# Moving the product of denominator and high part from VectorE to GpSimd, with the whole denominator in one VectorE operation and a new order of calls

### What does this kernel compute?

```python
out = einsum('hk,bskhg->bshg', softmax(weight), x_unf)       # 7 taps, 8 heads
x = (sigmoid(x @ w_gate) * (x @ w_val)) @ w_out              # 192 -> 1536 -> 192
h = x @ w_in                                                 # 192 -> 2048
P = a[0] + a[1]*h + a[2]*h**2 + a[3]*h**3
Q = 1.0 + abs(b[0])*abs(h) + abs(b[1])*h**2
out = (P / (Q + 1e-06)) @ w_out2                             # 2048 -> 192
```

### What does the change do?

The product of denominator and high part is done by GpSimd as a plain multiplication. For that the denominator in SBUF has to be whole, with its constant 1 + 1e-6, which before was added by the product and by the logarithm. The square now takes the root of |b1| as its scale, so that the PSUM bank holds |b1| h^2, and the one VectorE operation of the denominator adds the bank, the constant and the magnitude. The root is found once near the start, by 11 operations of VectorE on 128x1 tiles. The six calls in the drain that raised the denominator by its constant on ScalarE are gone. The product of the last pair stays on VectorE. The calls of all engines stand in another order.

```diff
     def square(i, w, p):
-        nc.scalar.activation(h, h, ACT.Square).then_inc(square_done, 1)
+        if isinstance(count, int) and count == 1:
+            act.wait_ge(root_step, ROOT_STEPS)
+        nc.scalar.activation(h, h, ACT.Square, scale=root_b[:]).then_inc(square_done, 1)
     def log(i, w, p):
-        nc.scalar.activation(ring(seed, j), ring(denom, j), ACT.Ln,
-                             bias=1.0 + RATIONAL_EPS).then_inc(log_done, 1)
-    def raise_denominator(i, w, p):
-        act.wait_ge(denom_done, count)
-        nc.scalar.activation(den, den, ACT.Identity, bias=1.0 + RATIONAL_EPS).then_inc(raised_done, 1)
-    def log_raised(i, w, p):
-        act.wait_ge(raised_done, whole(j // 2))
-        nc.scalar.activation(ring(seed, j), ring(denom, j), ACT.Ln).then_inc(log_done, 1)
+        nc.scalar.activation(ring(seed, j), ring(denom, j), ACT.Ln).then_inc(log_done, 1)
...
     # GpSimd
+    def product(i, w, p):
+        pool.wait_ge(frac_high_done, parted(count))
+        den = ring(denom, j)
+        nc.gpsimd.tensor_tensor(den, den, ring(frac_high, j, 2, HIGH_RING).bitcast(F32),
+                                ALU.mult).then_inc(product_done, 1)
     def chunk(i):
         split_gated(i - 1, 2, 2)
+        product(i - 1, 2, 0)
         low_fraction(i - 1, 2, 0)
+        product(i - 1, 2, 1)
         low_fraction(i - 1, 2, 1)
         split_gated(i - 1, 3, 0)
         split_gated(i - 1, 3, 1)
         split_gated(i - 1, 3, 2)
         split_x0_main(i)
+        product(i - 1, 3, 0)
+        product(i - 1, 3, 1)
         low_fraction(i - 1, 3, 0)
         low_fraction(i - 1, 3, 1)
         split_gated(i, 0, 0)
         split_gated(i, 0, 1)
         split_gated(i, 0, 2)
+        product(i, 0, 0)
+        product(i, 0, 1)
         low_fraction(i, 0, 0)
+        split_gated(i, 1, 0)
         low_fraction(i, 0, 1)
-        split_gated(i, 1, 0)
         split_gated(i, 1, 1)
+        product(i, 1, 0)
         split_gated(i, 1, 2)
+        product(i, 1, 1)
         low_fraction(i, 1, 0)
         low_fraction(i, 1, 1)
         split_gated(i, 2, 0)
...
     # VectorE
     def denominator(i, w, p):
-        nc.vector.scalar_tensor_tensor(den, pair_banks(i, w, p), abs_b[:, 1:2], ring(seed, j),
-                                       ALU.mult, ALU.add).then_inc(denom_done, 1)
+        nc.vector.scalar_tensor_tensor(den, ring(seed, j), 1.0 + RATIONAL_EPS, pair_banks(i, w, p),
+                                       ALU.add, ALU.add).then_inc(denom_done, 1)
-    def product(i, w, p):
-        dve.wait_ge(frac_high_done, parted(count))
-        nc.vector.scalar_tensor_tensor(den, den, 1.0 + RATIONAL_EPS,
-                                       ring(frac_high, j, 2, HIGH_RING).bitcast(F32),
-                                       ALU.add, ALU.mult).then_inc(product_done, 1)
+    def last_product(i, w, p):
+        dve.wait_ge(frac_high_done, parted(count))
+        nc.vector.tensor_tensor(den, den, ring(frac_high, j, 2, HIGH_RING).bitcast(F32),
+                                ALU.mult).then_inc(last_product_done, 1)
+    def root_denominator():
+        b = abs_b[:, 1:2]
+        dve.wait_ge(soft_act, 2)
+        nc.vector.tensor_single_scalar(root_work[:].bitcast(U32), b.bitcast(U32), 1,
+                                       ALU.logical_shift_right).then_inc(root_step, 1)
+        nc.vector.tensor_single_scalar(root_b[:].bitcast(U32), root_work[:].bitcast(U32), ROOT_GUESS,
+                                       ALU.add).then_inc(root_step, 1)
+        for n in range(ROOT_ROUNDS):          # 3 rounds of Newton
+            nc.vector.reciprocal(root_work[:], root_b[:]).then_inc(root_step, 1)
+            nc.vector.scalar_tensor_tensor(root_work[:], root_work[:], b, root_b[:],
+                                           ALU.mult, ALU.add).then_inc(root_step, 1)
+            nc.vector.tensor_scalar(root_b[:], root_work[:], 0.5, None, ALU.mult).then_inc(root_step, 1)
```

The new order, shown on VectorE's calls in the first half of a looped chunk:

```diff
     def chunk(i):
         cubic(i, 0, 1)
         denominator(i, 0, 0)
-        product(i - 1, 3, 0)
+        conv_tap(i + 1, 0)
         denominator(i, 0, 1)
+        split_x1_main(i)
+        sum_x1_tail(i)
         rest(i - 1, 3, 0)
-        sum_x1_tail(i)
-        split_x1_main(i)
+        split_x1_tail(i)
         gate(i, 0, 0)
-        split_x1_tail(i)
         gate(i, 0, 1)
-        product(i - 1, 3, 1)
+        rest(i - 1, 3, 1)
         gate(i, 0, 2)
-        rest(i - 1, 3, 1)
         high_fraction(i, 0, 0)
-        conv_tap(i + 1, 0)
+        conv_tap(i + 1, 1)
         quadratic(i, 1, 0)
         cubic(i, 1, 0)
         quadratic(i, 1, 1)
+        cubic(i, 1, 1)
         denominator(i, 1, 0)
-        cubic(i, 1, 1)
         high_fraction(i, 0, 1)
         denominator(i, 1, 1)
-        product(i, 0, 0)
-        conv_tap(i + 1, 1)
         rest(i, 0, 0)
-        product(i, 0, 1)
         gate(i, 1, 0)
+        rest(i, 0, 1)
```

More of the change, by code:

```diff
@@ L9 @@
 F32R = mybir.dt.float32r
+U32 = mybir.dt.uint32
 ALU = mybir.AluOpType
@@ L35 @@
 WARM_UPS = 5
+ROOT_ROUNDS = 3
+ROOT_STEPS = 2 + 3 * ROOT_ROUNDS
+ROOT_GUESS = 0x1FBD1DF5
 UP_TILES = H_TILES + 2 * G_TILES
@@ L575, in _ @@
             down_gated(0, 0, 0)
+            up_gate(0, 2, 0)
+            up_gate(0, 2, 1)
             down_gated(0, 0, 1)
[L577 to L579 removed]
             up_gate(0, 2, 2)
             up_val(0, 2, 0)
+            down_gated(0, 0, 2)
             down_gated(0, 1, 0)
             up_val(0, 2, 1)
+            down_gated(0, 1, 1)
             up_val(0, 2, 2)
[L585 removed]
             up_gate(0, 3, 0)
[L587 removed]
+            up_gate(0, 0, 2)
             down_gated(0, 1, 2)
[L589 removed]
             up_val(0, 3, 0)
             up_val(0, 3, 1)
+            up_gate(0, 3, 1)
             down_gated(0, 2, 0)
+            up_gate(0, 3, 2)
             up_val(0, 3, 2)
@@ L770, in round_x0_tail @@
                 if is_chunk(i):
+                    if isinstance(i, int) and i == 0:
+                        act.wait_ge(tail0_copied, 4)
                     after(act, tail_in, 64 * i)
@@ L892, in exp @@
                     nc.scalar.activation(ring(seed, j), ring(seed, j), ACT.Exp, scale=-1.0).then_inc(seed_done, 1)
+            load_piece(act, "val", 1)
+            sigmoid_table()
+            load_piece(act, "out1", 0)
             round_weights("gate", 0)
-            load_piece(act, "val", 1)
-            load_piece(act, "out1", 0)
+            double_first_tail(act, nc.scalar.copy, 0)
+            round_x0_main(0)
             round_weights("val", 0)
[L898 to L902, removed]
             round_x0_tail(0)
@@ L933, in _ @@
             round_gated(0, 2, 2)
+            round_weights_main("out2", 0)
             sigmoid(0, 3, 1)
-            round_weights_main("out2", 0)
+            round_weights_tail("out2", 0)
+            round_gated(0, 3, 0)
             sigmoid(0, 3, 2)
-            round_gated(0, 3, 0)
+            round_x0_main(1)
             round_x0_tail(1)
-            round_x0_main(1)
             round_gated(0, 3, 1)
             round_gated(0, 3, 2)
-            round_weights_tail("out2", 0)
+            sigmoid(1, 0, 0)
             copy_x1_part(1)
+            sigmoid(1, 0, 1)
             round_x1_main(1)
-            sigmoid(1, 0, 0)
             round_x1_tail(1)
-            sigmoid(1, 0, 1)
-            sigmoid(1, 0, 2)
             round_gated(1, 0, 0)
             round_gated(1, 0, 1)
+            sigmoid(1, 0, 2)
             round_gated(1, 0, 2)
+            magnitude(1, 1, 0)
             slope(1, 1, 0)
-            magnitude(1, 1, 0)
             sigmoid(1, 1, 0)
@@ L957, in _ @@
             square(1, 1, 0)
+            log_table()
+            log(1, 1, 0)
             round_gated(1, 1, 0)
+            slope(1, 1, 1)
             magnitude(1, 1, 1)
-            slope(1, 1, 1)
             slope(1, 2, 0)
@@ L975, in _ @@
             sigmoid(1, 2, 2)
-            round_gated(1, 2, 0)
             log_table()
             log(1, 2, 0)
+            exp(1, 2, 0)
+            round_gated(1, 2, 0)
+            slope(1, 2, 1)
+            magnitude(1, 2, 1)
             round_gated(1, 2, 1)
-            exp(1, 2, 0)
-            magnitude(1, 2, 1)
-            slope(1, 2, 1)
+            slope(1, 3, 0)
             magnitude(1, 3, 0)
-            slope(1, 3, 0)
             square(1, 2, 1)
@@ L1001, in chunk @@
                 log(i - 1, 3, 1)
+                round_gated(i - 1, 3, 0)
                 exp(i - 1, 3, 0)
-                round_gated(i - 1, 3, 0)
                 exp(i - 1, 3, 1)
+                magnitude(i, 0, 0)
+                slope(i, 0, 0)
                 round_gated(i - 1, 3, 1)
+                slope(i, 0, 1)
+                magnitude(i, 0, 1)
+                round_gated(i - 1, 3, 2)
                 round_x0_tail(i)
[L1007 to L1011, removed]
                 round_x0_main(i)
@@ L1082, in _ @@
             sigmoid(chunks - 1, 3, 2)
-            round_gated(chunks - 1, 3, 0)
             log_table()
```

(139 more changed lines are left out.)

135 lines of the change are left out of this document (64 added, 71 removed).

### Where does the old version spend its time?

How to read it: one execution, slowest core, us unless ns; L and a number is a source line. 1 busy time by engine, 2 the same in 40 slices (tenths; PEclk the granted TensorE clock), 3 DMA queues, 4 the chain that set the end, 5 groups by cost and what they waited for, 6 DMA issues and landing times. The chain is left out here.

```text
span 1296.8 us, 16898 instructions
## 1 busy us (share of the span) xinstructions
PE 1249.4 (96%) x5452; PEld 1011.5 (78%) x5452; DVE 1240.6 (96%) x1188; ACT 1101.5 (85%) x1281; POOL 656.2 (51%) x340
## 2 busy tenths in 40 slices
PE   8989999999999999999999999999999999999888
PEld 6777788887878878888887878888888887878642
DVE  7879999999999999999999999999999999999997
ACT  6588888988988988898988988888898988989784
POOL 2525455455455546455555455545455545554442
PEclk9999999999999999999999999999999999999899
DMA  9000000000100000000000100000000000000100
GB/s 230 23 1 21 1 13 21 10 24 0 33 0 12 21 8 25 0 16 17 12 21 0 33 0 12 21 8 25 0 18 14 12 21 0 20 1 13 37 13 12
DMA packets 17592, 24.84 MB, mean 19 GB/s; under 512 B 2336, under 2 KB 11680, under 8 KB 17568
## 3 DMA queue, kind: packets, MB, share of 16 engines
q1 hardware_dynamic: 15648, 22.47, 6.2%
q10 hardware_dynamic: 1920, 2.07, 0.7%
HBM read 14.31 MB, written 6.29 MB: 16 GB/s over the span
## 5 line engine op out<-in xcount | busy, mean ns | idle before, releaser
L1180 POOL TENSOR_TENSOR frac_low<-denom,seed 128x1024 fp32r<-128x1024 f32 x121 | 357.5, 2955 | 521.0 <-DVE denom L1434 521.0
L1171 POOL TENSOR_TENSOR gated_low<-gated,gated_high 128x512 fp32r<-128x512 f32 x192 | 263.0, 1386 | 75.0 <-ACT gated_high L821 75.0
L419 PE MATMUL up_ps<-x_high,up_high 128*128 128x512 f32 x637 | 253.5, 398 | 22.4 <-DVE denom L1361 9.3
L420 PE MATMUL up_ps<-x_high,up_low 128*128 128x512 f32 x637 | 241.9, 380 | 0.0
L421 PE MATMUL up_ps<-x_low,up_high 128*128 128x512 f32 x637 | 241.9, 380 | 0.0
L422 PE MATMUL up_ps<-x_tail_high,up_tail 128*128 128x512 f32 x637 | 241.9, 380 | 0.0
L423 PE MATMUL up_ps<-x_tail_low,up_tail 128*128 128x512 f32 x637 | 241.7, 379 | 0.0
L832 ACT ACTIVATE seed<-up_ps,coef 128x1024 f32<-128x1024 f32 x128 | 142.2, 1111 | 50.3 <-POOL frac_low L1180 30.0
L419 PEld LDWEIGHTS up_ps<-x_high,up_high 128*128 128x128 f32 x637 | 120.3, 189 | 79.3 <-DVE denom L1361 41.6
L1371 DVE TENSOR_TENSOR numer<-up_ps,numer 128x1024 f32<-128x1024 f32 x128 | 156.1, 1219 | 24.2 <-ACT seed L832 18.8
L859 ACT ACTIVATE up_ps<-up_ps 128x1024 f32<-128x1024 f32 x128 | 129.3, 1010 | 56.6 <-DVE numer L1379 51.2
(11 more groups left out here) (117 smaller groups left out, 2303.1 us busy)
## 6 DMA issues: line engine op xcount, KB each, us to landing
x_raw<-x_chunks SPq DMA_DIRECT2D x16, 393.0 KB, 3.1
out_chunks<-out_main SPq DMA_DIRECT2D x16, 256.0 KB, 2.0
tail_twice<-conv SPq DMA_DIRECT2D x60, 64.0 KB, 2.0
out_chunks<-tail_part SPq DMA_DIRECT2D x16, 128.0 KB, 2.3
numer<-w_out SPq DMA_DIRECT2D x1, 1536.0 KB, 9.5
seed<-w_out ACTq DMA_DIRECT2D x1, 1152.0 KB, 13.6
denom<-w_in SPq DMA_DIRECT2D x2, 512.0 KB, 4.7
gated<-w_out SPq DMA_DIRECT2D x4, 192.0 KB, 3.0
```

The source lines that it names most:

```text
L419: nc.tensor.matmul(acc, up_high[:, cols], alternate(x["high"][:]), start=True, stop=False)
L420: nc.tensor.matmul(acc, up_low[:, cols], alternate(x["high"][:]), start=False, stop=False)
L1171: nc.gpsimd.tensor_tensor(gated_low[:, b], gated[:, b], gated_high[:, b], ALU.subtract).then_inc(gated_low_done, 1)
L1180: nc.gpsimd.tensor_tensor(ring(frac_low, j, 2, LOW_RING), ring(denom, j), ring(seed, j), ALU.mult).then_inc(frac_low_done, 1)
```

### How fast was the old version?

| | before |
|---|---|
| time, median of 3 runs | 1298.38 us (1297.99 to 1298.49) |
| time of the profiled execution | 1298.82 us |
| its span | 1296.8 us |
| TensorE matmul busy | 1249.4 us (96%), 5452 matmuls |
| VectorE busy | 1240.6 us (96%), 1188 instructions |
| ScalarE busy | 1101.5 us (85%), 1281 instructions |
| GpSimd busy | 656.2 us (51%), 340 instructions |
| mean granted TensorE clock | 0.997 |

### Did it help?

The edit cost 8.0% of the run time.

| | before | after |
|---|---|---|
| time, median | 1298.43 us | 1402.45 us (1401.53 to 1402.88) |
| ratio | | 1.0801, 95% interval 1.0782 to 1.0819 |
| span of the profiled execution | 1296.8 us | 1399.5 us |
| TensorE matmul busy | 1249.4 us | 1257.6 us |
| VectorE busy, instructions | 1240.6 us, 1188 | 1330.1 us, 1078 |

What follows compares the result with a forecast made beforehand. VectorE was taken as fullest before the change, TensorE as setting the pace after it. Winning back 2.6 us in each of about 14 chunks gave 37 us, the drain 5: 1298.4 - 37 - 5 = 1256 us, range 1236 to 1284.

Steps and rivals of the forecast that it cites:

- What bounds the kernel: Steady part: VectorE fullest at 196.3 of 200 us, TensorE 5% waits; after the change TensorE sets the pace at 73.4 us.
- What the change removes and adds: Per chunk: 8 products, 10.1 us, leave VectorE; GpSimd gets some 22 us, reaching 63 us; ScalarE stays at 68 us.
- What VectorE is left with: Per chunk of 340 matmuls: VectorE falls from 75.9 to about 66 us, under TensorE's 73.4 us.
- The term for the slowing: Per chunk: a busier GpSimd perhaps slows VectorE from about 66 to 68 us.
- The order of calls: No size of its own; calls queueing in fixed orders was one reason to win back only 2.6 of 3.9 us a chunk.
- The other side's reason: Longer chain through GpSimd adds 0.5 us more TensorE waiting in each of 64 windows: about 1330 us; chance of slower 0.08.
- The drain: End of the kernel, VectorE busy 46.8 of 50 us: fewer products and six fewer ScalarE operations give about 5 us.

### Why was the prediction wrong?

The prediction was 1256 us (1236 to 1284), with 0.89 for faster; measured were 1402.45 us against 1298.43 us.

**The main cause.** VectorE operations that read two tensors from SBUF stand still while GpSimd reads SBUF, and the profile counts that as their busy time. In the changed kernel 180 of 390 such operations stood still, 252 us in all, against 62 of 511 and 27 us before. Stand-still is here what such an operation took beyond its undisturbed length (1.28 us for a high fraction, 1.01 us for a tap), and own work is VectorE's busy time less stand-still. The balance of the profiled spans in us:

| kernel | span | own work of VectorE | stand-still | idle |
|---|---|---|---|---|
| before | 1297 | 1214 | 27 | 56 |
| changed | 1399 | 1078 | 252 | 69 |
| changed, product on VectorE | 1505 | 1228 | 192 | 85 |
| old order, product on GpSimd | 1408 | 1085 | 124 | 199 |
| changed, nobody waits for GpSimd's multiplication | 1442 | 1078 | 279 | 85 |
| changed, a fill instead of the product | 1347 | 1081 | 158 | 108 |
| changed, taps with one SBUF input | 1324 | 1077 | 172 | 75 |
| before, taps with one SBUF input | 1281 | 1212 | 4 | 64 |

The change took 136 us of own work from VectorE and gave it 225 us of stand-still and 13 us of idle time: 102 us, the measured difference of the spans (102.7 us). TensorE's clock explains little of it: the granted clock was near its full level in both kernels (0.997 and 0.985 in the mean), an upward matmul was recorded with 385 ns instead of 380, and by this balance a slower TensorE could show only in the 13 us of idle time. Two experiments show that it is the reads. With GpSimd's product replaced by a fill of the same tile, which reads only one column of it (the product is left out of the result), no operation stood still beside the fill and the time fell to 1349.5 us; with the 90 later taps at their places but with one SBUF input (the sum over the taps is left out), they went from 1823 to 1003 ns and the time fell by 77 us to 1325.6 us.

The Trainium skill, SBUF — State Buffer, "Who interferes with whom", says that a VectorE instruction with two SBUF inputs contends with a GpSimd instruction that reads SBUF and not with one that only writes, and that the later one blocks until the earlier is through. The traces agree: 2011 ns in the mean for the rest with two SBUF inputs, 1213 ns for the denominator with one, 1.28 us for a rest beside a fill. A blocked operation ends nearly one own length after GpSimd's: 0.81 us for a tap of 1.01 us, 1.08 us for a high fraction of 1.28 us.

**What bounds the kernel: right.** The prediction took VectorE for the fullest engine of the kernel before, at 196.3 of 200 us, and read about 5% of waits behind TensorE's 197.3 us. VectorE bounds the changed kernel too, where TensorE was forecast to set the pace: TensorE waited 81.0 us for VectorE's denominator and 37.8 us for its gated product.

**What the change removes and adds: right, nearly to size.** GpSimd's product took 2.54 us where 2.56 to 2.96 was said, and GpSimd was busy 64 us of a chunk, where 63 was said. ScalarE had 69 us, where 68 was said. Between 200 and 1100 us VectorE's own work fell from 74.8 to 65.4 us a chunk, by 9.4 us where 10.1 was forecast.

**What VectorE is left with: the step that failed.** The prediction left VectorE about 66 us a chunk, "perhaps 68 if a busier GpSimd slows it". It was busy 191.8 of 200 us, 81 us of a chunk of 84.9. The term for the slowing was put at 2 us a chunk, from no row, and measured 16.4 us between 200 and 1100 us (1.6 us before the change). That term alone turns VectorE's 65.4 us of own work, under TensorE's 73.4, into 82 us, over it.

The trace of the kernel before had two signs. Its high fraction took 1334 ns in the mean and 1.28 us undisturbed, and the 14 of 122 that started while GpSimd ran took 1.78 us: not a mild slowing of all, but stops of a few. And GpSimd's low part took 2955 ns in the mean against 2.39 us for its fastest tenth: 97 of the 121 were drawn out, 69 us in all. So the two engines already got in each other's way, but mostly it was GpSimd that waited, and it was idle half of the time. VectorE's stops were rare because the old order let it work on PSUM beside GpSimd's low part, as here in the trace before:

```profile
703.59 3.02 POOL L1180 TENSOR_TENSOR frac_low<-denom,seed 128x1024 fp32r<-128x1024 f32 x1 [2.17 <-DVE denom L1434]
```

```profile
703.34 1.00 DVE L1289 SCALAR_TENSOR_TENSOR conv<-x_raw,tap_w,conv 128x768 f32<-128x768 f32 x1
704.27 1.21 DVE L1371 TENSOR_TENSOR numer<-up_ps,numer 128x1024 f32<-128x1024 f32 x1
705.52 1.28 DVE L1379 SCALAR_TENSOR_TENSOR numer<-numer,coef,up_ps 128x1024 f32<-128x1024 f32 x1
```

The tap started first and kept its length; the low part, 0.25 us behind it, took 3.02 us. The quadratic and the cubic, which read `up_ps`, ran beside it undisturbed. In that kernel 78 of VectorE's 511 operations with two SBUF inputs started while GpSimd ran, in the changed one 204 of 390.

**The order of calls: not priced at all.** The prediction took the new order as neutral. What it does depends on where the product is:

| time in us | product on VectorE | product on GpSimd |
|---|---|---|
| old order | 1298.4 (old form of the denominator) | 1409.9 |
| new order | 1506.4 | 1402.5 |

With the product back on VectorE and the new order kept, GpSimd having no more to do than before, the kernel took 208 us more than before, with 192 us of stand-still. My placing of that product directly ahead of the rest has a part in this, but the high fraction and the taps, placed as in the changed kernel, hold 130 us of it. Within the new order the move of the product does gain: 1506 to 1402 us. Within the old order it loses: 1298 to 1410 us. With the product on GpSimd the new order is 7 us (0.5%) the faster one. So neither the move nor the order can be charged with the 104 us alone. Which moved calls of the new order do the harm was not tried one by one.

**The other side's reason: wrong for this kernel, real beside it.** The prediction named the longer chain of a pair through GpSimd, with more waiting for it, as the way to a slower kernel. In the changed kernel VectorE waited 0.5 us in all before the rests, and ScalarE's wait for the low part fell from 30.0 to 8.0 us. With nobody waiting for GpSimd's multiplication, but GpSimd reading as much, the kernel was not faster (1444.6 us, some of it from a wait that this edit brought in). With the old order and the product on GpSimd the chain does count: VectorE waited 87.6 us for the product. The new order traded idle time for stand-still: VectorE's idle time is 69 instead of 199 us, its stand-still 252 instead of 124 us.

**The drain: too small to matter.** 5 us of gain were forecast for it from fewer operations. The operations that invert the last pairs read two SBUF tensors too; they stood still for 5 us, and one of them took 3.05 us in the chain that ended last. From the start of the 5200th of the 5452 matmuls to the end the kernel takes 100.0 us, and took 95.0 us before, so the forecast gain did not come. How much of that each operation has was not taken apart.

### What carries over to other kernels?

Before work is moved from VectorE to GpSimd, count not only the two engines' busy time but the VectorE operations with two SBUF inputs that will run beside GpSimd's reads; each such meeting can cost VectorE the whole remaining length of the GpSimd operation, up to 2.1 us here. A mean only a few per cent above the undisturbed length can hide full stops that the order of calls happens to avoid: split the group into those that started while GpSimd ran and the others, and look whether GpSimd's own operations are longer than their fastest. Place operations with a PSUM input, or with one SBUF input, beside GpSimd's reads, and judge a move and an order together, as a good order for one assignment can be a bad one for the other.

### What did the runs show of the hardware that was not expected?

- Blocking goes both ways and is counted as busy: GpSimd's split of the gated tile went from 1386 to 1658 ns in the mean with the new order, and was 1638 ns with the product back on VectorE.
- A fill by GpSimd (1.80 us for 2046 bf16 elements) blocked no VectorE operation, and a multiplication by a column of weights with one SBUF input kept its 1.00 us in the mean of the 59 cases that started beside GpSimd's operations.
- With the product on VectorE in both, the old and the new order of calls differ by 208 us (1298 and 1506 us), though GpSimd has the same 340 instructions; the form of the denominator differs too, at 1277 and 1214 ns.
